# Value-logit matmuls with 128 instead of 16 moving columns

## What was changed

The moving operand `enb` has 128 columns instead of 16 for each pair; the 112 new ones are zeros, set by the clear that was there. Each matmul writes 128 PSUM columns from the place where it wrote 16, so that each overwrites the zeros of the one before, and the tile in PSUM begins 12 columns earlier to have room. VectorE reads the same values as before.

```diff
-        enb = s1("enb", [P, HP, 2 * E], F32)
+        enb = s1("enb", [P, HP, P], F32)
...
-        ve_ps, ids_ps = bank[2][:, 300:300 + 2 * E * (QT + 1)], bank[2][:, 420:420 + IDS_W]
+        ve_ps, ids_ps = bank[2][:, BAND:], bank[2][:, 420:420 + IDS_W]
...
-                    mm = pe.matmul(ve_ps[:, j * 2 * E:(j + 1) * 2 * E], vT_sb[s][:, j * P:(j + 1) * P], en,
+                    mm = pe.matmul(ve_ps[:, j * 2 * E:j * 2 * E + P], vT_sb[s][:, j * P:(j + 1) * P], en,
                                    start=True, stop=True)
...
-                at = ve_ps[:, 2 * E * QT:].rearrange("p (h e) -> p h e", e=E)
+                at = ve_ps[:, 2 * E * QT:2 * E * (QT + 1)].rearrange("p (h e) -> p h e", e=E)
```

## The program it belongs to

```python
scores = q @ k.T / sqrt(64); scores = where(is_sink | in_window, scores, -1e9)
a = exp(scores - max); attn = (a / (sum(a) + 1e-9)) @ v          # 2 x 8 heads, 768 x 64
x = attn as [1536, 512]
logits = x / (|x| + 1e-6) @ (emb / (|emb| + 1e-6)).T / tau        # 8 experts
out[t] = gate[t] * (relu(x[t] @ w1[e]) @ w2[e]),  e = argmax      # 512 -> 1024 -> 512
g = out @ w_in; return max(0.01 * g, g) @ w_out                   # 512 -> 2048 -> 512
```

## Where the time went without the edit

| what | value |
|---|---|
| median of 3 runs | 691.08 us (689.37 to 697.68) |
| profiled execution, its own time | 694.7 us |
| its span | 693.0 us |
| TensorE busy, matmul | 630.4 us (91%) |
| TensorE weight loads | 507.5 us (73%) |
| VectorE busy | 312.7 us (45%) |
| ScalarE busy | 288.6 us (42%) |
| mean granted TensorE clock | 0.948 |
| share of line L718 in the last chain | 2% |

### Profiler output for the unedited kernel

The page is one execution under the profiler, slowest core; times in us unless marked ns, Lnnn a source line. Parts: engine busy times, 40 slices in busy tenths (PEclk is TensorE's granted clock), DMA queues, the critical chain, the costliest instruction groups (busy, mean ns, idle before and its releaser), DMA issues.

```text
span 693.0 us, 10452 instructions
## 1 busy us (share of the span) xinstructions
PE 630.4 (91%) x3090; PEld 507.5 (73%) x3091; DVE 312.7 (45%) x814; ACT 288.6 (42%) x590; POOL 141.0 (20%) x218
## 2 busy tenths in 40 slices
PE   1899999997289999999899939999999999999997
PEld 0777767775267887888788827888878888788886
DVE  3256576565559217457617443333342222322222
ACT  1266565465068327548627533333342222322222
POOL 3112111111056226446626430000000000000000
PEclk9999897799589999999999968999999999999999
DMA  7346553342639415374935455000030000100001
GB/s 244 92 153 171 167 157 94 107 113 52 240 93 332 165 48 192 131 267 170 330 107 193 149 187 196 1 0 1 0 122 0 0 0 0 61 0 0 0 0 61
DMA packets 48994, 76.17 MB, mean 110 GB/s; under 512 B 19449, under 2 KB 25593, under 8 KB 48449
## 3 DMA queue, kind: packets, MB, share of 16 engines
q1 hardware_dynamic: 46160, 66.61, 29.3%
q0 software_dynamic: 2800, 9.18, 3.9%
HBM read 64.77 MB, written 11.01 MB: 109 GB/s over the span
## 4 chain that ended last, share of the span: by engine, by line
PE 54%; issue 19%; POOLq 8%; POOL 7%; DVE 7%; DMA 2%; DVEq 2%; ACT 1%; SPq 0%; ACTq 0%
PE bank L909 12%; PE bank L910 12%; PE bank L911 12%; PE bank L741 4%; PE bank L754 3%; POOLq L488 3%; POOL loB L521 3%; PE bank L778 2%; PE bank L718 2%; PE bank L777 2%; POOL x_blk L474 2%; POOLq L496 2%; PE bank L787 1%; DVE p_sb L1097 1%; PE bank L967 1%
## 5 line engine op out<-in xcount | busy, mean ns | idle before, releaser
L1484 DVE TENSOR_TENSOR g_sb<-g_sb,bank 128x512 f32<-128x512 f32 x48 | 33.0, 688 | 145.7 <-ACT g_sb L684 145.7
L684 ACT ACTIVATE g_sb<-bank 128x512 f32<-128x512 f32 x48 | 28.7, 598 | 151.8 <-PE bank L911 151.8
L909 PE MATMUL bank<-yT_hi,hiA 128*128 128x512 f32 x192 | 75.8, 395 | 1.5 <-DVE yT_lo L1472 1.5
L909 PE MATMUL bank<-hiB,gT_hi 128*128 128x512 f32 x192 | 75.4, 393 | 0.5 <-DVE gT_lo L1486 0.3
L910 PE MATMUL bank<-yT_lo,hiA 128*128 128x512 f32 x192 | 75.5, 393 | 0.0
L911 PE MATMUL bank<-yT_hi,loA 128*128 128x512 f32 x192 | 75.4, 393 | 0.0
L911 PE MATMUL bank<-hiB,gT_lo 128*128 128x512 f32 x192 | 74.8, 389 | 0.0
L910 PE MATMUL bank<-loB,gT_hi 128*128 128x512 f32 x192 | 74.7, 389 | 0.0
L1427 DVE TENSOR_TENSOR loB<-raw,hiB 128x512 fp32r<-128x512 f32 x64 | 55.6, 905 | 24.2 <-ACT hiB L614 23.9
L559 ACT ACTIVATE pT<-bank 128x256 f32<-128x256 f32 (+1 forms) x96 | 35.0, 389 | 53.7 <-PE bank L754 52.6
L741 PE MATMUL bank<-k_sb,q_sb 64*128 64x288 f32 (+1 forms) x192 | 39.9, 500 | 11.9 <-issue 11.9
(11 more groups left out here) (220 smaller groups left out, 1251.0 us busy)
## 6 DMA issues: line engine op xcount, KB each, us to landing
raw<-in_w SPq DMA_DIRECT2D x32, 1024.0 KB, 6.4
raw<-in_w_in SPq DMA_DIRECT2D x4, 1024.0 KB, 5.2
raw<-in_w_out SPq DMA_DIRECT2D x4, 1024.0 KB, 9.3
k_sb<-in_kT SPq DMA_DIRECT2D x8, 480.0 KB, 4.3
vT_sb<-in_vT SPq DMA_DIRECT2D x8, 448.0 KB, 4.6
q_sb<-in_qT SPq DMA_DIRECT2D x8, 384.0 KB, 3.5
v_sb<-in_v SPq DMA_DIRECT2D x8, 384.0 KB, 4.5
x_tokens<-xc SPq DMA_DIRECT2D x24, 128.0 KB, 1.8
```

Of the source, the lines that this page charges most:

```text
L909: pe.matmul(ps, lhs_hi, rhs_hi, start=first_, stop=False)
L1484: dve.tensor_tensor(g_sb[f % 2][:, :], g_sb[f % 2][:, :], g_ps[f % 2][:, :], ALU.max).then_inc(leaky_done, 1)
```

## A guess before measuring

The prediction took TensorE to bound the first attention stage, with the value-logit groups on the chain of waits. Its sum was 691.1 - 15.2 + 4 - 2 = 678 us, with a range of 668 to 693 us.

## On the chip

Faster: a run takes 1.4% less time than it did.

The changed kernel takes 679.98 us (median of 4 runs, 679.04 to 680.8) against 690.23 us for the kernel before (4 runs, 687.17 to 697.68): ratio 0.986, with a 95% interval of 0.9822 to 0.9898. The profiled executions are 680.41 us (span 678.7 us) and 694.7 us (span 693.0 us); the one of before is 4.5 us above its median, so the two traces lie 14.3 us apart where the medians lie 10.25 us apart.

What follows compares the result with a forecast made beforehand.

Steps and rivals of the forecast that it cites:

- The columns were said to be nearly free: Value-logit groups: 112 more columns in each of 112 records cost almost nothing, since weight loads set the pace.
- Most drops behind value-logit groups were said to vanish: First attention stage: 31.2 us of low clock cost 15.2 us; most goes, less some 4 us for remaining drops and waits.
- The price of 0.49 us for each us of low clock: One head pair in the attention stage: 7.2 us of low clock cost 3.5 us; applied to all, 15.2 us.
- An earlier rise at the start: Slow start of the attention stage: the clock rises earlier, which may bring 2 us more.
- The way to the other side: Attention stage: idle waits set the drops, and 128-column records take 214 ns at full clock too: 10 us more, 701 us.
- the chances of 0.45 and 0.50: Whole kernel: 0.45 for faster by over 2%, 0.50 for within 2%; 0.05 was left for slower by over 2%.

## Looking back

### Why the prediction came out right, and which terms were off

The forecast was 678 us, and 680 us were measured. The main cause is TensorE's clock: in the traces the time at the low clock between 40 us and the end of the attention stage fell from 31.0 to 4.5 us, and the slow start, in which the records run at half pace, became shorter, so that the third of the eight value-logit groups (the thin matmuls that were widened) began at 43.55 instead of 50.03 us. That this start too is the clock is read from the pace alone, as the profile's clock column shows 1.00 there. The attention stage ended at 153.27 instead of 168.98 us, 15.7 us earlier, and everything behind it took 524.0 us before and 525.4 us after. With the 112 zero columns taken away again and the new layout kept, the kernel took 695.25 us and had no gain left over the kernel before (ratio 1.0014, interval 0.9925 to 1.0104), with 25.1 us of low clock and the third group at 49.95 us; so it is the columns and not where the tiles lie. With 64 columns in place of 128 it took 690.84 us (ratio 0.9962, interval 0.9899 to 1.0024), with 18.1 us of low clock.

**The columns were said to be nearly free: right.** A record went from 124 to 131 ns at full clock (1.73 / 14 and 1.83 / 14), 0.1 us a group and 0.8 us for all eight. The forecast read this from a matmul of 128 columns at the low clock, 214 ns, beside 226 ns for 16 columns; that matmul loads 104 stationary columns and not 128, so it was not quite a like pair.

**Most drops behind value-logit groups were said to vanish, 15.2 us less 4 for what stays: right in kind, 2 us too much.** The price of 0.49 us for each us of low clock was taken from one pair, with the 7.2 us of a whole stretch of 40 us where the pair itself had 6.7, and holds only there: by the two traces it is 0.46 in that pair and 0.27 and 0.29 in the other two of the table. The table gives the time from one group to the next, by the two traces:

| from group to group | before | after | difference | low clock before | after |
|---|---|---|---|---|---|
| fourth to fifth group | 18.66 us | 15.60 us | 3.1 us | 6.7 us | 0 |
| sixth to seventh group | 22.35 us | 19.55 us | 2.8 us | 10.3 us | 0 |
| seventh to eighth group | 21.38 us | 19.40 us | 2.0 us | 10.3 us | 3.5 us |

The middle one shows where the rest went (stretches of the trace before and of the trace after; each line with the stretch and its length, the busy time and instructions of TensorE, of its weight loads, of VectorE, ScalarE and GpSimd, and the clock third from the right):

```profile
100.48:122.83 22.35, 20.48 (x118) 15.62 (x119) 15.36 (x74) 10.90 (x27) 4.44 (x5) 0.77 0.42 131
```

```profile
91.14:110.69 19.55, 16.27 (x119) 11.86 (x119) 16.38 (x74) 11.04 (x27) 4.44 (x5) 1.00 0.48 150
```

TensorE's work shrank by 4.2 us, but the pair by 2.8: idle time grew from 1.9 to 3.3 us. In this pair the routing of the first half runs on VectorE, 16.38 of 19.55 us busy, and the chain of waits after goes through VectorE from 86.4 to 110.7 us, with 0.4 us of it on TensorE: at full clock TensorE waits for VectorE here. From the third group to the end of the stage the gain is 15.7 - 6.5 = 9.2 us instead of 11.2.

**An earlier rise at the start was put at 2 us: this term was the most mis-sized; it measured 6.5 us.** The forecast gave no working for it. Before, the second group took 2.89 us at half pace, and the slow stretch ran on to 40 us; with 128 columns the pace rose at about 26 us, in the first unit behind the first group. The start was fast in all three traces with 128 columns in the first two groups (the changed kernel twice, and with only those two padded, where the third group began at 42.72 us but the low clock behind it grew to 48.1 us and the kernel took 692.6 us), and in one of the five traces with 16 or 64 columns there: with only the other six groups padded. That kernel's four runs scattered from 677.1 to 693.14 us. How often 16 columns leave the start slow stays open, and with it how much of the 6.5 us is the columns' doing.

**The sum.** The terms were 11.2 and 2 us, 13.2 together; the traces show 9.2 and 6.5 at the end of the attention stage. Of these 15.7 us, 1.4 were given back behind it: between the two traces TensorE's waits for the split hidden values in the expert stage grew from 3.9 to 6.6 us; a second trace of the changed kernel has 4.3 us, so this is not a cost of the change. The medians differ by 10.25 us only, because the trace before was of an execution 4.5 us above its median. That the forecast came within 2 us is partly luck: one term was 2 us too large and the other 4.5 us too small.

**The way to the other side, that waits for row maxima and not thin columns set the drops, was half right about the kernel before, and did not come about.** The change left those waits as they were, 4.1 us in five places in both traces, and the drops went all the same but for one of 3.4 us, which began at a group with an idle time of 1.51 us ahead of it. In the kernel before, two of the four drops came at groups with 0.20 us of idle time or none ahead of them, so long waits are not needed for a drop at a thin group. Yet with 16 columns and the group issued early enough not to wait, the kernel took 684.79 us (ratio 0.9865, interval 0.9826 to 0.9903), with the slow start and one drop of 14 us left, which came behind a wait of 1.32 us and at no thin group. In this kernel most of the later drops could be taken away from either side; taking away the waits left 14.3 us of low clock, the columns 4.5 us.

**The spread.** The kernel before took 684.5 to 710.1 us in 26 runs on one chip and 689.3 to 706.6 us in 13 on another; the changed one 676.25 to 680.8 us in eight runs. The mean granted clock tells the two apart in each of these runs: 0.935 to 0.959 before, 0.962 to 0.970 after. It does not tell the long runs of the kernel before from its short ones: the two longest, 707.35 and 710.11 us, have its highest clocks, 0.959 and 0.957. A longer slow start, which this clock leaves out, would fit; no trace of such a run shows it. The ratios 0.986 and 0.9777 of the same change have intervals that overlap (0.9822 to 0.9898 and 0.9702 to 0.9853), on either side of 2%, as the chances of 0.45 and 0.50 had it.

The Trainium skill, in "TensorE: Matmul & The Clock Gate", section "What's actually happening", gives the two levels as 1.2 and 2.4 GHz and says that the number of slow matmuls at the start differs from run to run of one kernel. The trace agrees with the two levels: in the kernel before, the granted clock is 0.50 from 104 to 108 us, inside a drop, and 1.00 outside the drops. The second is not shown here: the two traces of the changed kernel have the same start, and the other kernels have one trace each. The same page's section "HAM oscillation — how this bites in real kernels" describes matmuls of a thin dimension between which TensorE waits for transfers and the clock falls, and advises padding that dimension. Here zeros in the moving columns worked, but the waits were another kind: none was for a transfer in this stage, the longest ahead of a group was 1.7 us, and with only the first two groups padded the clock stayed at 0.54 over 40 us in which TensorE was busy without a gap.

### What to carry to other kernels

Look at the granted clock by stretches of a few microseconds, and at what TensorE did where it falls: a group of thin matmuls can be as cheap as it looks by its own time and still cost several us in the matmuls behind it. Where the pace of such records hardly depends on their columns, zero columns are worth trying; here 128 did it for 7 ns a record and 64 did not. See first whether a wait ahead of the thin group can go: issuing it earlier took away more than half of the low clock here without a zero column. Price the gain stretch by stretch, since a faster TensorE soon waits for the next engine, and compare the spread and the mean clock of many runs as well as the medians, because one trace shows only one of the ways in which such a kernel runs.

### What the runs showed that was not expected

- A drop can last far longer than the group where it begins: with 128 columns in the first two groups and 16 in the other six the clock fell behind a group at 76.57 us and stayed low to 117 us, through another 16-column group that took 2.89 us, with TensorE busy all the time. The drops of the kernel before lasted 3.4 to 10.2 us.
- The granted clock stands at 1.00 in every stretch up to 40 us of all traces, also where a group takes 3.17 us instead of 1.73. In the first 40 us the clock must be read from the pace of the records.
- With 64 columns the start was the slowest of all, the third group at 55.42 us against 50.03 us with 16, in the one execution that was profiled.
